# Attention: query and result turns as halves of 64 rows into pairs of banks, in two visits each, with ScalarE's result copies moved

## What was changed

Query turns are made from halves of 64 rows: rows 0 to 63 of a tile go into the first bank of a pair, rows 64 to 127 into the second, 64 columns each. There are two visits instead of three, of five and four tiles: the first into the pair `nm`, the second into the pair `tr`, `kv` (now one tensor `trkv`), and a copy takes both banks of a pair at once. The first visit waits for all quotients of the unit before, the second stands behind the third projection. VectorE takes the second group of quotients earlier, ahead of `less(0)` and the second maximum. Result turns are made the same way, both visits into `trkv`, one at the start of an odd step and one behind its first projection; ScalarE's copies of them stand among the exponentials of the even step, and before the sums' copy in the last one. `t_go` is a semaphore that is raised and that nobody waits for.

```diff
@@ -107,12 +107,14 @@
     sqt = at("sqt", [P, 2 * RJ, HD], 49152)
     xs = at("xs", [P, RJ, 2, HD], 67776)
 
-    pj, tr, kv, nms = banks
+    pj, trkv, nms = banks
+    tr, kv = (trkv[:, r, :] for r in range(2))
     nm = [nms[:, r, :] for r in range(2)]
     last_x = (kv, tr, pj[1][:, 1, :])
 
-    qf_banks = (tr, nm[0], kv)
-    x_banks = (tr, nm[1], kv)
+
+    qf_banks = (nms, trkv)
+    XT = OG * (UNITS // 2 - 1)
 
     ld_t = [sem(f"ld_t{a}") for a in range(2)]
     ld_qk = [sem(f"ld_qk{a}") for a in range(2)]
@@ -127,6 +129,7 @@
     g_id = sem("g_id")
     v_om = sem("v_om")
     t_qf = sem("t_qf")
+    t_go = sem("t_go")
     p_pj = sem("p_pj")
     p_kv = sem("p_kv")
     p_nm = sem("p_nm")
...
@@ -358,45 +361,44 @@
                                     start=(j == MIX), stop=(j == RJ - 1))
             mm.then_inc(p_kv, 1)
 
-        def turn_qf(i, n, a, g):
-
-            if g == 1:
+        def halves(eng, pair, lo, hi, source, done):
+
+
+            eng.sem_inc(t_go, 1)
+            for j in range(lo, hi):
+                for r in range(2):
+                    rows = slice(HD * r, HD * r + HD)
+                    mm = eng.transpose(pair[:, r, (j - lo) * HD:(j - lo + 1) * HD], source(rows, j), ident[rows, rows])
+            mm.then_inc(done, 1)
+
+        def turn_qf(i, n, a, t):
+
+
+            if t == 0:
+                eng.wait_ge(a_exb, PG * i + 2)
                 eng.wait_ge(a_exa, PG * i + 3)
+                need(eng, v_nm, OG * i)
             else:
-                eng.wait_ge(a_exb, PG * i + 2 + g // 2)
-
-
-            if g == 0:
-                need(eng, a_qf, 3 * i)
-            elif g == 1:
-                need(eng, v_nm, OG * (i - 1) + 1)
+                eng.wait_ge(a_exb, PG * i + 3)
+                eng.wait_ge(a_kv, i + 1)
+            halves(eng, qf_banks[t], *O_GROUPS[t], lambda rows, j: feat[a][rows, RJ + j, :], t_qf)
+
+        def turn_x(n, t, unit):
+
+
+            if t == 0:
+                eng.wait_ge(v_nm, 2 * OG * (n + 1))
+                eng.wait_ge(a_qf, OG * unit)
             else:
-                eng.wait_ge(a_kv, i + 1)
-            bank = qf_banks[g]
-            for j in range(3):
-                mm = eng.transpose(bank[:, j * P:(j + 1) * P], feat[a][:, RJ + 3 * g + j, :], ident[:, :])
-            mm.then_inc(t_qf, 1)
-
-        def turn_x(n, g, unit):
-
-
-
-            if g == 0:
-                eng.wait_ge(v_nm, 2 * OG * (n + 1))
-                eng.wait_ge(a_qf, 3 * unit + 1)
-            elif g == 2:
-                eng.wait_ge(a_qf, 3 * unit + 3)
-            for j in range(3):
-                mm = eng.transpose(x_banks[g][:, j * P:(j + 1) * P],
-                                   xs[:, 3 * g + j, :, :].rearrange("p h d -> p (h d)"), ident[:, :])
-            mm.then_inc(t_xs, 1)
+                eng.wait_ge(a_xs, OG * n + 1)
+            halves(eng, trkv, *O_GROUPS[t], lambda rows, j: xs[rows, j, :, :].rearrange("p h d -> p (h d)"), t_xs)
...
-        def output(i, n, a, t, before=False):
+        def output(i, n, a, t):
 
 
             lo, hi = O_GROUPS[t]
-            eng.wait_ge(a_qf, 3 * i + (hi + 2) // 3)
+            eng.wait_ge(a_qf, OG * i + t + 1)
             if t == 0:
                 eng.wait_ge(a_kv, i + 1)
-            elif before:
-
-                need(eng, a_xs, 3 * n - 1)
             need(eng, v_nm, OG * (i - 1) + t + 1)
...
@@ -438,13 +437,15 @@
 
         def step(i, n, a, last):
             x = (i + 1, n + a, 1 - a)
-            before = a == 0 and not (isinstance(i, int) and i == 0)
+            turns = a == 1 and not (isinstance(i, int) and i == 1)
+            if turns:
+                turn_x(n - 1, 0, i)
             if last:
+                turn_x(n - 1, 1, i)
                 sums(i, n, a)
                 turn_qf(i, n, a, 0)
                 dense["up"](eng, 0, 0, (v_sb, PG * UNITS - 1))
                 turn_qf(i, n, a, 1)
-                turn_qf(i, n, a, 2)
                 dense["up"](eng, 0, 1, (a_exb, PG * UNITS - 1))
                 output(i, n, a, 0)
                 output(i, n, a, 1)
@@ -455,38 +456,44 @@
 
 
             project(*x, 0)
+            if turns:
+                turn_x(n - 1, 1, i)
             if not (isinstance(i, int) and i == 0):
                 project(*x, 1)
             sums(i, n, a)
             if isinstance(i, int) and i == 0:
                 project(*x, 1)
-            for g in range(3):
-                turn_qf(i, n, a, g)
+            turn_qf(i, n, a, 0)
             project(*x, 2)
-            if before:
-                for g in range(3):
-                    turn_x(n - 1, g, i)
+            turn_qf(i, n, a, 1)
             output(i, n, a, 0)
-            output(i, n, a, 1, before)
+            output(i, n, a, 1)
...
     def scalar(eng):
-        def copy_x(n, g, bank=None):
-
-            bank = bank if bank is not None else x_banks[g]
-            eng.wait_ge(t_xs, 3 * n + g + 1)
+        def x_at(n, lo, hi):
             at = xT[:, :].rearrange("p (e b j c t) -> p e c j b t", e=2, b=2, j=RJ, c=DC)
-            eng.activation(at[:, bass.ds(n // DC, 1), bass.ds(n % DC, 1), 3 * g:3 * g + 3, :, :]
-                           .rearrange("p e c j b t -> p (e c j) b t"),
-                           bank[:, 0:3 * P].rearrange("p (j b t) -> p j b t", b=2, t=HD),
+            return at[:, bass.ds(n // DC, 1), bass.ds(n % DC, 1), lo:hi, :, :].rearrange("p e c j b t -> p (e c j) b t")
+
+        def turned(pair, lo, hi):
+            return pair[:, :, 0:(hi - lo) * HD].rearrange("p b (j t) -> p j b t", t=HD)
+
+        def copy_x(n, t):
+            lo, hi = O_GROUPS[t]
+            eng.wait_ge(t_xs, OG * n + t + 1)
+            eng.activation(x_at(n, lo, hi), turned(trkv, lo, hi), ACT.Copy).then_inc(a_xs, 1)
+
+        def copy_last(n, g):
+            eng.wait_ge(t_xs, XT + g + 1)
+            eng.activation(x_at(n, 3 * g, 3 * g + 3), last_x[g][:, 0:3 * P].rearrange("p (j b t) -> p j b t", b=2, t=HD),
                            ACT.Copy).then_inc(a_xs, 1)
 
-        def copy_qf(i, n, a, g):
-            eng.wait_ge(t_qf, 3 * i + g + 1)
-            bank = qf_banks[g]
-            eng.activation(qfT[:, 3 * g:3 * g + 3, :].rearrange("p t c -> p (t c)"),
-                           bank[:, 0:3 * P], ACT.Copy).then_inc(a_qf, 1)
+        def copy_qf(i, n, a, t):
+            lo, hi = O_GROUPS[t]
+            eng.wait_ge(t_qf, OG * i + t + 1)
+            eng.activation(qfT[:, lo:hi, :].rearrange("p j (b t) -> p j b t", t=HD), turned(qf_banks[t], lo, hi),
+                           ACT.Copy).then_inc(a_qf, 1)
 
...
@@ -525,19 +532,20 @@
 
         def step(i, n, a, last, chunk=None):
             x = (i + 1, n + a, 1 - a)
-            before = a == 0 and not (isinstance(i, int) and i == 0)
+            turns = a == 0 and not (isinstance(i, int) and i == 0)
             if last:
+                copy_x(n - 1, 0)
+                copy_x(n - 1, 1)
                 copy_kv(i, n, a)
                 copy_qf(i, n, a, 0)
                 dense["sig"](eng, 0, 0)
                 copy_qf(i, n, a, 1)
-                copy_qf(i, n, a, 2)
                 dense["high"](eng, 0, 0)
                 dense["sig"](eng, 0, 1)
                 dense["high"](eng, 0, 1)
                 dense["sig"](eng, 0, 2)
                 for g in range(3):
-                    copy_x(n, g, last_x[g])
+                    copy_last(n, g)
                 return
             if isinstance(i, int) and i == 0:
                 copy_kv(i, n, a)
@@ -547,14 +555,9 @@
                 if isinstance(i, int) and i == UNITS - 2:
                     exps_a(*x, 0)
                 copy_kv(i, n, a)
-            for g in range(3):
-                copy_qf(i, n, a, g)
+            copy_qf(i, n, a, 0)
+            copy_qf(i, n, a, 1)
             exps_b(*x, 1)
-            if before:
-                for g in range(3):
-                    copy_x(n - 1, g)
-            elif a == 0:
-                exps_a(*x, 0)
             if isinstance(i, int) and i == UNITS - 2:
 
                 exps_a(*x, 1)
@@ -562,10 +565,18 @@
                 exps_b(*x, 2)
                 exps_a(*x, 2)
                 return
+            if isinstance(i, int) and i == 0:
+                exps_a(*x, 0)
             exps_b(*x, 2)
-            if before or a == 1:
+            if turns:
+
+
+                copy_x(n - 1, 0)
+            if not (isinstance(i, int) and i == 0):
                 exps_a(*x, 0)
             exps_a(*x, 1)
+            if turns:
+                copy_x(n - 1, 1)
             exps_a(*x, 2)
             if chunk is not None:
                 high(i, n, a, chunk)
...
@@ -669,7 +680,7 @@
             bank, r, lo, hi = quotient(t)
             eng.wait_ge(v_rc, OG * i + t + 1)
             if a == 0:
-                need(eng, t_xs, 3 * n - 1 + t)
+                need(eng, t_xs, OG * (n - 1) + t + 1)
             eng.tensor_tensor(xs[:, lo:hi, a, :], bank[:, :, 0:HD], r.to_broadcast([P, hi - lo, HD]), ALU.mult)\
```

(55 more changed lines are left out.)

## The program it belongs to

```python
def _attn_ref(q, k, v, omega):          # q, k, v: (4, 8, 576, 64), omega: (128, 64)
    m, D = omega.shape
    scale = 1.0 / np.sqrt(np.sqrt(D))
    q_s, k_s = (q * scale, k * scale)
    def phi(x):
        proj = np.einsum('bhsd,md->bhsm', x, omega)
        sq = np.sum(x * x, axis=-1, keepdims=True) / 2.0
        h = proj - sq
        h = h - np.max(h, axis=-1, keepdims=True)
        return np.exp(h) / np.sqrt(m)
    q_p, k_p = (phi(q_s), phi(k_s))
    kv = np.einsum('bhsm,bhsd->bhmd', k_p, v)
    z = np.sum(k_p, axis=2)
    num = np.einsum('bhsm,bhmd->bhsd', q_p, kv)
    den = np.einsum('bhsm,bhm->bhs', q_p, z)[..., None] + 1e-06
    return (num / den).astype(np.float32)
# x (2304 x 512) = attention output; then x = gelu-like(x @ w_in) @ w_out with d_ff 2048;
# then each token goes to one of 8 experts (512 -> 1024 -> 512), weighted by its gate
```

## The kernel as it stood

| quantity | value |
|---|---|
| time, median of 3 runs | 763.19 us (763.08 to 763.32) |
| profiled execution | 762.2 us, span 760.4 us, granted clock 0.998 |
| PE / DVE / ACT / POOL busy | 743.1 / 344.8 / 313.5 / 346.2 us |
| attention, 46.70 to 61.50 us (about one pair of units) | DVE 12.94, ACT 13.81, PE 14.09 us busy |
| attention, 91.83 to 106.50 us (one pair of units) | DVE 12.80, ACT 11.76, PE 13.96 us busy |

### Profiler output for the unedited kernel

The page is one execution under the profiler, slowest core; times in us unless marked ns, Lnnn a source line. Parts: engine busy times, 40 slices in busy tenths (PEclk is TensorE's granted clock), DMA queues, the critical chain, the costliest instruction groups (busy, mean ns, idle before and its releaser), DMA issues.

```text
span 760.4 us, 15603 instructions
## 1 busy us (share of the span) xinstructions
PE 743.1 (98%) x5614; PEld 661.6 (87%) x5615; DVE 344.8 (45%) x885; ACT 313.5 (41%) x701; POOL 346.2 (46%) x290
## 2 busy tenths in 40 slices
PE   7999999999999999999999999999999999999996
PEld 6888887888888888888888888999999999999996
DVE  6888886111232443335433446764852332232231
ACT  4999887332432223322241322454325325325210
POOL 7999971344422221322232222268627538438431
PEclk9999999999999999999999999999999999999999
DMA  8788650111050000200030000540173523421121
GB/s 317 255 285 299 226 177 2 46 52 55 15 222 0 1 1 23 87 0 0 0 110 2 1 1 0 208 158 28 42 260 114 185 62 124 159 62 31 31 63 33
DMA packets 26634, 71.04 MB, mean 93 GB/s; under 512 B 3280, under 2 KB 4688, under 8 KB 26464
## 3 DMA queue, kind: packets, MB, share of 16 engines
q1 hardware_dynamic: 22896, 59.87, 22.8%
q0 software_dynamic: 3264, 10.03, 4.3%
q10 hardware_dynamic: 432, 0.59, 0.2%
HBM read 56.85 MB, written 13.63 MB: 93 GB/s over the span
## 4 chain that ended last, share of the span: by engine, by line
PE 89%; DVE 6%; issue 2%; ACT 1%; DMA 0%; POOL 0%; DVEq 0%; POOLq 0%; ACTq 0%
PE pj L860 26%; PE nm L1071 14%; PE pj L1528 8%; PE kv L1071 6%; PE tr L1071 6%; PE kv L1572 6%; PE nm L1572 6%; PE nm L1528 5%; PE pj L336 3%; DVE pj L614 2%; PE pj L1585 1%; PE kv L357 1%; PE nm L420 1%; PE tr L1524 1%; PE kv L377 1%
## 5 line engine op out<-in xcount | busy, mean ns | idle before, releaser
L1045 POOL TENSOR_TENSOR gl<-sg,gh 128x512 fp32r<-128x512 f32 (+1 forms) x80 | 94.8, 1185 | 282.7 <-ACT gh L882 282.7
L876 DVE TENSOR_TENSOR sg<-pj,sg 128x512 f32<-128x512 f32 (+1 forms) x80 | 50.9, 637 | 210.7 <-ACT sg L869 210.7
L869 ACT ACTIVATE sg<-pj 128x512 f32<-128x512 f32 (+1 forms) x80 | 44.2, 553 | 139.3 <-PE pj L860 139.2
L860 PE MATMUL pj<-xh,win_h 128*128 128x512 f32 x256 | 100.0, 391 | 0.5 <-DVE xl L904 0.5
L860 PE MATMUL pj<-xh,win_l 128*128 128x512 f32 x256 | 99.6, 389 | 0.0
L860 PE MATMUL pj<-xl,win_h 128*128 128x512 f32 x256 | 99.6, 389 | 0.0
L882 ACT ACTIVATE gh<-sg 128x512 fp32r<-128x512 f32 (+1 forms) x80 | 47.2, 590 | 100.0 <-PE tr L1071 61.1
L1006 DVE SCALAR_TENSOR_TENSOR raw<-pj,xT 128x512 f32<-128x512 f32 x96 | 62.5, 689 | 20.0 <-ACT pj L947 13.2
L1528 PE MATMUL pj<-xTh,W 128*128 128x288 f32 x320 | 71.3, 300 | 0.2 <-DVE xTl L1787 0.2
L1332 POOL TENSOR_TENSOR W<-wraw,W 128x1024 fp32r<-128x1024 f32 x28 | 66.2, 2392 | 8.3 <-ACT W L1328 8.3
L860 PEld LDWEIGHTS pj<-xh,win_h 128*128 128x128 f32 x256 | 48.1, 188 | 10.6 <-DVE xl L904 0.7
(11 more groups left out here) (311 smaller groups left out, 1764.5 us busy)
## 6 DMA issues: line engine op xcount, KB each, us to landing
wraw<-in_moe_w SPq DMA_DIRECT2D x7, 2048.0 KB, 10.7
qk<-in_qk_n SPq DMA_DIRECT2D x14, 576.0 KB, 5.7
qkT<-in_qk_t SPq DMA_DIRECT2D x14, 576.0 KB, 5.1
ve<-in_v_z SPq DMA_DIRECT2D x16, 325.0 KB, 4.5
y_rows<-ys SPq DMA_DIRECT2D x18, 256.0 KB, 2.4
stage<-in_moe_w_in SPq DMA_DIRECT2D x8, 512.0 KB, 4.7
y_early<-ys SPq DMA_DIRECT2D x16, 256.0 KB, 2.9
raw<-in_moe_w_out SPq DMA_DIRECT2D x12, 256.0 KB, 2.7
```

Source lines behind the costliest of these rows:

```text
L860: mm = eng.matmul(ph[f % 3][:, 0:tiles_of(n) * P], w[f // F1A][:, c, f % F1A, :], x[:, c, :], start=(c == 0 and w is win_h and x is bh), s ...
L869: eng.activation(sg[f % 2][:, at], ph[f % 3][:, at], ACT.Sigmoid, scale=1.702).then_inc(a_sg, 1)
L876: eng.tensor_tensor(sg[f % 2][:, at], ph[f % 3][:, at], sg[f % 2][:, at], ALU.mult).then_inc(v_g, 1)
L1045: eng.tensor_tensor(gl[f % 3][:, at], sg[f % 2][:, at], gh[f % 3][:, at].bitcast(F32), ALU.subtract).then_inc(g_gl, 1)
```

## Measured

The edit cost 1.1% of the run time.

The changed kernel took 771.55 us (median of 4 runs, 770.70 to 771.77) against 763.13 us (4 runs, 762.78 to 763.32): the ratio is 1.0109, 95% interval 1.0091 to 1.0126. It is 8.4 us slower. The forecast of 766.5 us had the direction; it was 5 us short, and the time lies above its range (760.5 to 771 us). The profiled execution is the fastest of the four: 770.7 us with a span of 768.8 us and a mean granted clock of 0.996; the other three took 771.5 to 771.8 us at 0.993. TensorE's busy time fell from 743.1 to 735.5 us, while the kernel became longer: the half turns do save work, and TensorE waits more.

What follows compares the result with a forecast made beforehand. VectorE was taken to set the attention stage's pace, with TensorE nearly gapless from 123.71 us. 763.2 + 2 to 3 (steady) + 1 (end) gave 766.5 us, range 760.5 to 771 us.

Steps and rivals of the forecast that it cites:

- VectorE sets the pace and its new order costs 0.4 us in an even step: Attention steps: VectorE divides the second group before the second maximum, starting it 0.4 to 0.5 us later; even step about 0.4 us longer.
- The exponentials of the second group come about 1 us later and eat 0.6 us of slack: Attention steps: these exponentials wait behind a second copy, about 1 us later; the next projection's product had some 0.6 us slack.
- An odd step costs 0.2 us net, so a pair costs 0.6 us: Attention steps: odd about 0.2 us, even about 0.4 us; seven pairs about 4 us, half if gaps absorb it.
- The first dense product starts 1 to 2 us later, less 0.4 us returned: Last attention step: sums wait behind the second result turn, starting near 124 us; half-width turns return some 0.4 us.
- Half turns save work where it isn't the limit: Attention stage: TensorE's cheaper half-width turns save work off the limit; no steady-step gain was given.
- The 0.54 us wait of VectorE for the third projection of an odd step goes away: Odd attention step: the third projection no longer queues behind all the turns, so VectorE's 0.54 us wait disappears.
- The strongest way to the faster side: Attention stage: VectorE's order is free and the 0.54 us wait goes, giving 0.6 us per pair, 759 us; faster 0.25.

## Looking back

### Why the prediction was right in direction and wrong in size

The change made the kernel 8.4 us slower (763.13 to 771.55 us). The main cause is waiting for ScalarE's queue, and in the last step for VectorE's too, in two places of about equal weight: with the waits of the last step removed the kernel took 768.01 us, with the pace of the steps mended as well 764.21 us. (Attention runs in steps, an even and an odd one to a pair; the "first maximum" is VectorE's first instruction on a step's first projection, and stretches are counted from it.)

**The pace of the attention steps, 3.8 us.** The result copies stand among ScalarE's exponentials at the end of an even step, so the next step's first exponentials start 2.44 us behind its first maximum instead of 1.65 us; the third projection waits for them, the second query turn stands behind that projection, its copy comes late and holds up the direct exponentials, and these release the next projection. Putting the result turns and copies of all pairs back into the even step, where only the last pair's had been put back, took 2.1 us off (771.25 to 769.13 us); putting the second query turn ahead of the third projection alone took 1.4 us off (771.55 to 770.13 us); and both together brought a pair of steps from 15.39 to 14.76 us, against 14.65 us before the change.

**The last step, 3.5 us, its lower clock included.** Two waits stand there in series. TensorE may not begin the sums before both result copies are made, which ScalarE takes behind rounding and the last exponentials: 2.95 and 0.78 us of waiting. And the first query turn into the quotient pair waits for quotients that VectorE takes behind its 2.5 us split of the dense block's operand. With the last pair's result turns and copies put back the kernel took 771.25 us, with the first dense product put ahead of the first query turn 772.01 us, with both 768.01 us. The wait for the quotients alone, put into the kernel before, made it 3.0 us slower (763.27 to 766.22 us), and 1.7 us in its profiled execution, which has no lower clock there (765.0 us). On top, TensorE's granted clock was 0.55 to 0.57 from 128.2 to 132.1 us, and the sums took 2.25 us instead of 1.38 and the first query turn 0.80 instead of 0.53; from these two an estimate of the clock's share in this stretch is 1.1 us. With both waits gone the granted clock stayed at 1.00; no run removes the lower clock and leaves the waits.

Now the steps of the forecast of 766.5 us:

- *VectorE sets the pace and its new order costs 0.4 us in an even step.* This step failed. The new order alone, in the kernel before, changed nothing (763.50 us, ratio 1.0001, interval 0.9991 to 1.0010). The even step, which was to be 0.4 us longer, took 7.45 us against 7.47 us. VectorE showed no idle time there, and yet the next first maximum had started just when its projection's product arrived (projection at 47.86 us, maximum at 48.84 us, and 0.98 to 0.99 us apart in five more pairs). The maximum was bound by TensorE's projection, and the work added to VectorE ran in its shadow.
- *The exponentials of the second group come about 1 us later and eat 0.6 us of slack.* Right, and it was the odd step's real cause. They came 1.39 us later (5.17 instead of 3.78 us behind the first maximum), and the maximum behind them waited 0.52 us. I had counted the copy's wait for the projection, but not that ScalarE was already late when the step began.
- *An odd step costs 0.2 us net, so a pair costs 0.6 us.* The sum came near by luck, by two errors that cancel: the pair costs 0.74 us while weights are rounded, all of it in the odd step (7.94 against 7.18 us), and 0.20 us afterwards. The total over the steady steps was forecast at 2 to 3 us and measured at 3.3 us in the profile.
- *The first dense product starts 1 to 2 us later, less 0.4 us returned.* The mechanism (sums behind the second result turn, behind the first result copy) was right. This is the term that was mis-sized, and the one that makes most of the miss: 1 us net forecast, 3.7 us longer in the profile (12.70 against 9.04 us) and 3.5 us back when mended. It left out that the sums wait for the second copy too, that the first query turn waits for quotients behind the split, though both waits are in the changed program, and that the lower clock can follow such a wait.
- *Half turns save work where it isn't the limit.* Wrong for this order. With full-width turns in the changed kernel the time was 777.26 us, 5.7 us more.
- *The 0.54 us wait of VectorE for the third projection of an odd step goes away.* It didn't: 0.45 us was left, since the third projection now waits for late exponentials.

The strongest way to the faster side, with VectorE's order free, was half true: the order is free, and the time still rose, because ScalarE's queue had become the limit.

A remainder of 1.0 us (764.21 us against 763.21 us, interval 0.3 to 1.8 us) stays in the version with both places mended; its last step is 1.05 us longer than before the change (10.09 against 9.04 us). With ScalarE's rounding of the dense operand moved between the two result copies that step fell to 9.39 us, and the kernel's 763.65 us can't be told from the time before the change. About 0.5 us of what the changed kernel's profile shows arose before the steady steps; profiles of kernels with the same first steps differ by as much there, so it is left open.

### What to carry to other kernels

Before a copy is moved to where its engine "is not yet asked", follow that engine's own queue to the next thing that somebody waits for: here the first exponentials of the odd step came 0.8 us later behind its first maximum with the copies among the exponentials of the even step, and 0.4 us of that went away when they were put back. An engine without idle time in the profile need not be the limit: look whether its instruction starts at the very moment at which another engine's product arrives. And where an edit adds more than one wait in front of the same work, remove them together before judging either, since in series each hides the other (0.3 us, nothing, and 3.5 us together). Look at the clock of all executions too: the profile is of one of them, and it can be the one without the lower clock.

### What the runs showed of the hardware

An idle stretch of TensorE was followed by the lower clock in some cases and not in others. Idle for 4.2 us but for 0.55 us of work, it got 0.57 and 0.55 in the two stretches behind; after a wait of 2.67 us in the kernel with the last result turns moved back it first ran at the upper level and then for 1.6 us (130.5 to 132.1) at 0.50, the lower level throughout; after a wait of 2.51 us in the kernel before with the added wait for the quotients the windows view shows 1.00. That last profile is of the fastest execution of its kernel (765.0 us, mean granted clock 0.998); the four others took 766.0 to 767.0 us at 0.995 or 0.996, so the same program met the lower clock in some executions and not in others, as far as these means show. The kernels with both waits of the last step removed had 0.997 to 0.999 in all but two executions, and these two (0.995) were the slowest of their kernel (765.06 and 765.54 us, median 763.65 us). The Trainium skill, "TensorE: Matmul & The Clock Gate", Part 1, says that the gate sets the clock by how busy TensorE has been recently, and that it passes half of the pulses, 1.2 GHz, when it finds it idle. The traces agree in the 0.50 to 0.57 behind the idle stretches.

At the full clock, eight turns of 64 rows into the two banks of a pair took 0.41 to 0.47 us in the timeline, four full turns of the same data 0.66 us; ten took 0.52 to 0.53 us against 0.74 to 0.77 us for five. The Trainium skill, "TensorEngine Tiling (Array Packing)", section "Key Properties", says that different tiles of the array can load weights and multiply in parallel, and the traces agree: twice the instructions take about 0.7 of the time. They show no single instruction's share in it. Its section "Gotcha 1: PSUM Pressure" says that different row tiles write to different banks; the change does so, and no run here puts both halves into one bank.
